# Attention and a folded Fourier transform: one pair of difference sums moved one slot later

## The edit

In the batches b = 1 to 3, VectorE runs `odd(b - 1, 0)` in slot t = 1, behind the maximum and ahead of the two low halves, instead of at the end of slot t = 0. ScalarE runs `eo_high(b - 1, 0)` behind the eight exponentials (`probs`) of slot t = 1 and the sine copy, instead of ahead of them. The last batch's own odd sums, done after the loop, stay.

```diff
 # ScalarE, slot n
                 if t == 3 and b >= 1:
                     y_high(b - 1, 3)
-                if t == 1 and b >= 1:
-                    eo_high(b - 1, 0)
                 if n == TILES - 2:
                     y_high(b - 1, 4)
                 probs(n + 1)
...
                 if t == 1 and b >= 2:
                     z_sine(b - 2, 2)
                 if t == 1 and b >= 1:
+                    eo_high(b - 1, 0)
                     y_high(b - 1, 0)
 # VectorE, slot n
                 if t == 1 and b >= 1:
+                    odd(b - 1, 0)
                     eo_low(b - 1, 1)
                     eo_low(b - 1, 0)
                 if n >= 1:
                     normalise(n - 1)
                 if n + 4 < K_APART:
                     copy_k(n + 4)
-                if t == 0 and b >= 1:
-                    odd(b - 1, 0)
-                    if b == 1:
-                        eo_low(0, 2)
+                if t == 0 and b == 1:
+                    eo_low(0, 2)
```

## The computation

```python
# q, k, v: 4 batches, 8 heads, 576 rows, 64 columns; window of 64 keys
attn = softmax(where(mask, q @ k.T / sqrt(D), -1e9)) @ v
x = attn.transpose(0, 2, 1, 3).reshape(4, 576, 512)
u = x + real(fft(fft(x, axis=1), axis=2))        # the transform
un = (u - mean(u)) / sqrt(var(u) + 1e-6)
x = u + relu(un @ w_ch1) @ w_ch2                 # 512 -> 2048 -> 512
# then a second block: mixing over rows (576 -> 256 -> 576)
# and over channels (512 -> 1536 -> 512)
```

## The kernel as it stood

| | before |
|---|---|
| median of 3 runs | 947.55 us (946.61 to 947.69) |
| profiled execution | 944.28 us, its span 942.5 us |
| TensorE matmuls busy | 915.2 us (97%) |
| VectorE busy | 330.9 us (35%) |
| ScalarE busy | 231.6 us (25%) |
| GpSimd busy | 177.7 us (19%) |
| 80 to 100 us: TensorE, VectorE, ScalarE | 20.00, 15.84, 14.27 us of 20 |
| 100 to 120 us: TensorE, VectorE, ScalarE | 17.14, 16.51, 14.42 us of 20 |

### One profiled run, no edit

How to read it: one execution, slowest core, us unless ns; L and a number is a source line. 1 busy time by engine, 2 the same in 40 slices (tenths; PEclk the granted TensorE clock), 3 DMA queues, 4 the chain that set the end, 5 groups by cost and what they waited for, 6 DMA issues and landing times.

```text
span 942.5 us, 14526 instructions
## 1 busy us (share of the span) xinstructions
PE 915.2 (97%) x5778; PEld 818.7 (87%) x5778; DVE 330.9 (35%) x590; ACT 231.6 (25%) x537; POOL 177.7 (19%) x200
## 2 busy tenths in 40 slices
PE   7889999999999999999999999999999999999997
PEld 6678878889999999999899998879998999998996
DVE  5878796354222222231222224541212222221211
ACT  4776863232111111121111112211111111111110
POOL 1546568474000000000000882000000000000000
PEclk9999999999999999999999999999999999999999
DMA  9999645321101001002003444850010201010000
GB/s 200 218 184 226 158 133 171 117 83 54 38 1 37 32 1 66 2 1 67 1 1 123 134 157 140 278 190 7 1 67 1 67 0 67 0 67 1 34 1 34
DMA packets 109391, 74.45 MB, mean 79 GB/s; under 512 B 71889, under 2 KB 86929, under 8 KB 109333
## 3 DMA queue, kind: packets, MB, share of 16 engines
q1 hardware_dynamic: 108692, 71.54, 27.3%
q0 software_dynamic: 640, 2.10, 0.6%
HBM read 54.74 MB, written 18.88 MB: 78 GB/s over the span
## 4 chain that ended last, share of the span: by engine, by line
PE 92%; DVE 2%; SPq 2%; issue 2%; DMA 1%; ACT 0%; DVEq 0%; ACTq 0%
PE ps L676 28%; PE ps L678 28%; PE ps L677 28%; PE ps L745 2%; PE ps L772 2%; PE ps L701 2%; PE ps L757 2%; PE ps L721 1%; SPq L361 1%; DMA ubE<-u_out 1%; DMA k_in<-in_k 1%; DVE unl L1331 0%; DVE yd L1470 0%; SPq L468 0%; DVE sc L1219 0%
## 5 line engine op out<-in xcount | busy, mean ns | idle before, releaser
L1422 DVE SCALAR_TENSOR_TENSOR hl<-ps,hh 128x384 fp32r<-128x384 f32 x168 | 93.7, 558 | 427.1 <-ACT hh L1135 427.0
L676 PE MATMUL ps<-unh,w1h 128*128 128x384 f32 x672 | 229.3, 341 | 0.7 <-DVE unl L1331 0.5
L678 PE MATMUL ps<-unh,w1l 128*128 128x384 f32 x672 | 226.3, 337 | 0.0
L677 PE MATMUL ps<-unl,w1h 128*128 128x384 f32 x672 | 225.7, 336 | 0.0
L1135 ACT ACTIVATE hh<-ps 128x384 fp32r<-128x384 f32 x168 | 82.7, 492 | 516.6 <-PE ps L678 516.6
L678 PE MATMUL ps<-w2h,hl 128*128 128x512 f32 x504 | 199.3, 395 | 0.0
L677 PE MATMUL ps<-w2l,hh 128*128 128x512 f32 x504 | 198.9, 395 | 0.0
L676 PE MATMUL ps<-w2h,hh 128*128 128x512 f32 x504 | 195.9, 389 | 0.0
L676 PEld LDWEIGHTS ps<-unh,w1h 128*128 128x128 f32 x672 | 126.3, 188 | 7.2 <-issue 1.0
L677 PEld LDWEIGHTS ps<-unl,w1h 128*128 128x128 f32 x672 | 126.3, 188 | 5.0
L678 PEld LDWEIGHTS ps<-unh,w1l 128*128 128x128 f32 x672 | 126.1, 188 | 0.0
(11 more groups left out here) (127 smaller groups left out, 904.7 us busy)
## 6 DMA issues: line engine op xcount, KB each, us to landing
w_raw<-in_moe_w_ch SPq DMA_DIRECT2D x56, 256.0 KB, 3.8
xt<-x_out SPq DMA_DIRECT2D x20, 256.0 KB, 3.5
ub<-u_mid SPq DMA_DIRECT2D x6, 768.0 KB, 4.5
x_out<-ub SPq DMA_DIRECT2D x6, 768.0 KB, 3.6
q_in<-in_q SPq DMA_DIRECT2D x16, 256.0 KB, 4.8
k_in<-in_k SPq DMA_DIRECT2D x16, 256.0 KB, 5.4
v_in<-in_v SPq DMA_DIRECT2D x16, 256.0 KB, 4.7
yd<-x_out SPq DMA_DIRECT2D x16, 256.0 KB, 4.4
```

The costliest lines, as they stand in the source:

```text
L676: mm(out_, lhs[0], rhs[0], start=first, stop=False)
L677: mm(out_, lhs[0], rhs[1], start=False, stop=False)
L678: return mm(out_, lhs[1], rhs[0], start=False, stop=last)
L1422: nc.vector.scalar_tensor_tensor(hl_[:, j % 2, :], ps[:, j % 2, 0:BLK], 0.0, hh_[:, j % 2, :].bitcast(F32), ALU.max, ALU.subtract)\
```

## Timing with the edit

Change in run time: +1.0%.

The changed kernel takes 956.14 us (median of 5 runs, 953.44 to 957.48) where the kernel before takes 946.61 us (5 runs, 944.25 to 947.69): a ratio of 1.0101, with a 95% interval of 1.0088 to 1.0115. It is slower, by 9.5 us, more than twice what was forecast, and outside the range. The profiled execution of the changed kernel took 957.48 us, with a span of 955.7 us.

What follows compares the result with a forecast made beforehand. The prediction took TensorE to bound this stage, busy without a gap. Losses of 1.2 + 2.0 + 1.2 = 4.4 us in the second to fourth batches, about 4.1 after recovery, gave 951.6 us, slower by 0.4%, range 948.8 to 953.6.

Steps and rivals of the forecast that it cites:

- The odd sums are hidden, ScalarE's order sets the delay: Third batch, second slot: the 2.0 us lost was to be set by ScalarE's order, not by the odd sums.
- The third batch loses 2.0 us: Third batch: second low half ends near 90.9, not 88.04; the scores start near 91.3, not 89.32; 2.0 us lost.
- The second batch loses 1.2 us: Second batch, where masking already waits for the odd sums: estimated loss of 1.2 us by the same chain.
- The fourth batch gains 1.3 us before the transposes and ends 1.2 us late: Fourth batch: up to 1.3 of TensorE's 1.51 us idle before the transposes goes; the chain ends about 1.2 us late.
- Sum 4.4 us, 4.1 with some recovery: Second to fourth batch: 1.2 + 2.0 + 1.2 = 4.4 us lost, about 4.1 after a little recovery in later waits.
- The other way, to 945.5 us: Early masking wins 1.3 to 1.5 us in two batches, the late low half is absorbed; time about 945.5 us.

## Review

### Why the prediction was wrong in size

The main cause: the lower halves of the folded sums (`eo_low`) reach TensorE late, and TensorE loses time twice by it, in the wait and by a lower granted clock behind it. In the third batch it waited 2.20 us for ScalarE's cast of the last upper half (`eo_high`), put behind eight exponentials; in the second batch it waited 2.02 us behind the moved odd sums and again 1.66 behind the cast, where it had waited 1.66 once. Behind these waits the clock fell to 0.50. The late cast alone is enough: with the odd sums back in the first slot the kernel took 958.03 us against 946.26 for the kernel before, no less than the whole change (956.14 against 946.61). With TensorE kept busy by added matmuls in the three waits, the clock stayed at 1.00 behind them and the changed kernel took 949.59 us, 3.3 us above the kernel before. So of the 9.5 us some 6 go with the clock by the medians; by the two profiled executions, which differ by 3.9 us in these two batches, it is some 4.

- *The odd sums are hidden, ScalarE's order sets the delay.* Right in the third batch: the odd sums ended at 94.2 us, the cast began at 96.47 behind the exponentials and the sine copy, the low half ended at 98.36. Two sizes were off there and did not decide it: the second odd subtraction took 0.42 us in its new place, not 1.38, and the low half 1.23, not 0.76. Wrong in the second batch: there TensorE reached the first low half early and waited 2.02 us for it behind the odd sums, and 2.03 us with the odd sums moved alone. About 1.1 of these 2.02 us are the low half's own length, 1.76 us (55.82 to 57.58) where it was 0.68. That half of the change by itself took 949.29 us, 3 us above the kernel before.
- *The third batch loses 2.0 us.* The wait was 2.20 us, so the chain was well read. The masking of the scores behind it, though, fell 5.3 us further back against the kernel before. This is the step that failed: the sum priced the delay of TensorE and then let every later matmul run at its old duration, so that the clock was priced at nothing. Behind the wait a sequence matmul took 0.47 us instead of 0.31, and the 32 score matmuls 1.98 instead of 1.11; the clock was 0.89 over 90 to 100 us and 0.77 over 100 to 110.
- *The second batch loses 1.2 us.* It lost 4.0. TensorE waited 2.02 and 1.66 us where it had waited 1.66 in all (so that it was not busy without a gap even before), and the clock behind was 0.83 over 10 us. The term was an estimate by analogy with the third batch, which has other TensorE work ahead of the first sequence product; the second batch has none, so that its wait for the first low half is bare. This term was too small even without the clock: 2.8 us in the execution with the added matmuls.
- *The fourth batch gains 1.3 us before the transposes and ends 1.2 us late.* Both were right: the wait of 1.51 us fell to 0.29, and the masking of the last tile fell 1.2 us further back, from 12.50 to 13.69 us behind the kernel before. The waits there were 0.65 and 1.02 us, and the clock stayed at 1.00 in the profiled execution of the changed kernel. In one execution with the added matmuls it fell to 0.66 over 10 us behind the same 1.02 us, so whether it falls there differs from run to run.
- *Sum 4.4 us, 4.1 with some recovery.* With the clock held up by the added matmuls the change costs 3.3 us (949.59 against 946.26). The sum of the waits thus lay near the mark, partly by luck, since the second batch's share was under half of what was lost there; the missing term was the clock, some 4 to 6 us.
- *The other way, to 945.5 us: early masking wins 1.3 to 1.5 us in two batches and the late low half is absorbed.* It won 1.2 us in the fourth batch, and in the second a wait of 0.72 us of TensorE for the masking is gone. The low half was not absorbed: the waits for it grew from 1.7 to 7.5 us.

The granted clock was 1.00 or 0.50 in these stretches, 2.4 or 1.2 GHz, and it fell behind waits for a low half. The Trainium skill, "TensorE: Matmul & The Clock Gate", section "Part 1: The HAM clock gate", says that the engine has these two levels and that how busy it has been recently sets which one is granted; the trace agrees, with 1.98 and 1.11 us for the same 32 matmuls.

The mean clock over a whole run tells the same without a trace: 0.989 to 0.992 in the five runs of the changed kernel, 0.993 to 0.997 in 13 of the kernel before. From the medians, 0.991 and 0.996, the clock would account for some 5 us, as an estimate. What stays open is why the profiled executions differ already in the first batch, ahead of the first moved call, by 3.6 us: TensorE stood 3.29 us in the middle of a group of score matmuls there, where it stood 1.56 in the kernel before, and waited 1.49 us more for a copy of v.

### What to carry to other kernels

A wait of the busiest engine has two prices: its own length, and the clock of what comes behind it; here the second was at least as large as the first. Before an operation is put behind another on a helper engine, follow its result to TensorE and ask whether TensorE has other work ready at that point: in the third batch it had, and the first low half cost no wait; where it has none, compare matmul durations on both sides of the wait. Where such a wait can't be avoided, matmuls whose results go unread can hold the clock, as the 16 to 18 ahead of each wait did here.

### What the runs showed of the hardware that was not expected

Single waits of TensorE, in a stage where it was otherwise busy, were followed by a granted clock of 0.50: one of 2.20 us in the third batch, and 2.02 and 1.66 us close together in the second. From 100 to 110 us the engine was busy throughout and the clock still 0.77. The length of the one wait does not say whether the clock falls. In the kernel before, the second batch's slot had one wait of 1.66 us, and the clock stayed at 1.00 from 50 to 70 us; but a wait of 1.56 us in its first batch was followed by 0.50:

```profile
41.57 0.48 PE L745 MATMUL ps<-kT,qT 64*64 64x128 f32 x9 [1.56 <-issue]
```

```profile
44.00:45.00 1.00, 1.00 (x6) 1.00 (x6) 0.93 (x4) 0.27 (x1) 0.92 (x2) 0.50 1.19 246
```

VectorE's subtraction for a low half, of the same shape each time, took from 0.68 to 1.76 us. The 1.76 us were in the second batch of the changed kernel, with GpSimd at work beside it throughout; that GpSimd is the reason was not tested.
